# The second layer's blocks kept in the banks of their products, and GpSimd's low parts in smaller operations at named events

**Trace summary.** One profiled execution on the slowest core, in us unless ns is written; L12 is line 12 of the kernel. 1 busy time (PEld: TensorE's weight loads), 2 busy tenths in 40 slices (PEclk: granted clock), 3 DMA queues, 4 the chain that ended last, 5 costly groups with the idle time before them and its releaser, 6 DMA issues.

```text
span 1108.8 us, 17705 instructions
## 1 busy us (share of the span) xinstructions
PE 1020.6 (92%) x5752; PEld 899.5 (81%) x5752; DVE 874.8 (79%) x1753; ACT 596.6 (54%) x1100; POOL 642.9 (58%) x612
## 2 busy tenths in 40 slices
PE   5878999999999999999999989898988989898988
PEld 4657888888888888888999987777877777777877
DVE  7899999999999899993476578777777867677673
ACT  6766665766666567654556544433344434434333
POOL 5659987778887778865576834333242424333340
PEclk9989999999999999999999999899999989899999
DMA  5138888788778978787335301211122121222111
GB/s 189 63 87 234 219 199 201 219 221 212 191 195 220 220 184 209 183 213 192 113 120 207 96 20 38 77 38 63 52 95 76 39 76 38 87 85 67 48 41 74
DMA packets 100699, 144.24 MB, mean 130 GB/s; under 512 B 10624, under 2 KB 72192, under 8 KB 100608
## 3 DMA queue, kind: packets, MB, share of 16 engines
q1 hardware_dynamic: 100608, 143.11, 47.1%
HBM read 102.96 MB, written 4.72 MB: 97 GB/s over the span
## 4 chain that ended last, share of the span: by engine, by line
PE 51%; DVE 27%; issue 10%; ACT 5%; SPq 5%; DMA 2%; DVEq 0%; ACTq 0%
PE shared L777 7%; PE scores L888 7%; PE y_ps L796 6%; PE shared L864 5%; DVE a_sum L1078 5%; PE scores L777 5%; PE scores L696 5%; PE scores L753 4%; PE y_ps L816 4%; DVE scores L972 4%; SPq L599 4%; DVE prob L998 4%; DVE h_sum L1094 3%; PE scores L864 2%; DVE kept L1094 2%
## 5 line engine op out<-in xcount | busy, mean ns | idle before, releaser
L1523 POOL TENSOR_TENSOR o_lo<-o_raw,o_hi 128x1024 fp32r<-128x1024 f32 x24 | 59.9, 2494 | 249.6 <-ACT o_hi L1298 249.6
L1191 ACT ACTIVATE prob<-scores,neg_max 128x576 f32<-128x576 f32 (+1 forms) x160 | 118.5, 741 | 117.1 <-DVE scores L972 111.9
L1311 ACT ACTIVATE gate<-h_sum 128x384 f32<-128x384 f32 x96 | 49.0, 525 | 238.3 <-DVE h_sum L1094 238.3
L1480 POOL TENSOR_TENSOR w_lo<-w_raw,wout_hi 128x512 fp32r<-128x512 f32 x96 | 126.8, 1321 | 36.5 <-ACT wout_hi L1234 36.4
L1473 POOL TENSOR_TENSOR w_lo<-w_raw,win_hi 128x512 fp32r<-128x512 f32 x96 | 129.0, 1344 | 20.5 <-ACT win_hi L1227 16.9
L972 DVE TENSOR_SCALAR_CACHE_REDUCE scores<-scores,consts 128x576 f32<-128x576 f32 (+1 forms) x160 | 129.1, 807 | 13.2 <-PE scores L696 12.5
L1467 POOL TENSOR_SCALAR prob<-prob,row_inv 128x576 f32<-128x576 f32 (+1 forms) x160 | 125.1, 794 | 24.9 <-DVE row_inv L986 24.7
L998 DVE SCALAR_TENSOR_TENSOR prob<-scores,limit,prob 128x576 f32<-128x576 f32 (+1 forms) x160 | 128.3, 808 | 0.7 <-ACT prob L1191 0.3
L1106 DVE TENSOR_TENSOR g_lo<-gate,g_hi 128x384 fp32r<-128x384 f32 x96 | 94.8, 1007 | 36.6 <-ACT g_hi L1319 34.3
L864 PE MATMUL shared<-b_hi,a_hi 128*128 128x384 f32 x192 | 66.5, 347 | 42.6 <-DVE h_sum L1094 42.6
L1012 DVE STREAM_TRANSPOSE blocks<-prob 128x576 f32<-128x576 f32 (+1 forms) x136 | 97.1, 751 | 6.5 <-DMA prob_t<-blocks 6.2
(11 more groups left out here) (149 smaller groups left out, 3008.2 us busy)
## 6 DMA issues: line engine op xcount, KB each, us to landing
w_raw<-slabs SPq DMA_DIRECT2D x94, 512.0 KB, 4.4
a_raw<-twin_in SPq DMA_DIRECT2D x24, 512.0 KB, 4.5
o_raw<-twin_out SPq DMA_DIRECT2D x24, 512.0 KB, 3.6
prob_t<-blocks SPq DMA_DIRECT2D x96, 120.0 KB, 3.1
k_raw<-k SPq DMA_DIRECT2D x32, 288.0 KB, 5.0
q_raw<-q SPq DMA_DIRECT2D x48, 192.0 KB, 4.4
prob_t<-blocks SPq DMA_DIRECT2D x96, 96.0 KB, 3.3
v_sb<-v SPq DMA_DIRECT2D x26, 320.0 KB, 5.1
```

The source lines that it names most:

```text
L1191: nc.scalar.activation(prob[0:m, j % PROBS, :].rearrange("p (a n) -> p a n", a=2), scores[j % 2][0:m, :, 0:HALF], ACT.Exp, bias=neg_max[0: ...
L1480: nc.gpsimd.tensor_tensor(out_of(w_lo, n), out_of(w_raw, n), wout_hi[n % OUT_HI][:].bitcast(F32), ALU.subtract).then_inc(wout_lo_ready, 1)
```

**Timings so far.**

| | before |
|---|---|
| time, median of 3 runs | 1115.77 us (1114.36 to 1116.49) |
| the profiled execution, its time / its span | 1110.57 us / 1108.8 us |
| TensorE (PE) busy | 1020.6 us, 92% |
| VectorE (DVE) busy | 874.8 us, 79% |
| ScalarE (ACT) busy | 596.6 us, 54% |
| GpSimd (POOL) busy | 642.9 us, 58% |
| mean granted TensorE clock | 0.975 |

**Reference program.**

```python
def _attn_ref(q, k, v, tau):               # 4 batches, 8 heads, 576 positions, 64 wide
    scale = 1.0 / np.sqrt(q.shape[-1])
    scores = scale * np.matmul(q, k.transpose(0, 1, 3, 2))
    thresh = np.max(scores, axis=-1, keepdims=True) - tau
    scores = np.where(scores >= thresh, scores, -1000000000.0)
    scores = scores - np.max(scores, axis=-1, keepdims=True)
    attn = np.exp(scores)
    attn = attn / (np.sum(attn, axis=-1, keepdims=True) + 1e-09)
    return np.matmul(attn, v)

def _moe_ref(x, w_in, w_out, s, b):        # 2304 tokens, 512 -> 2048 -> 512
    r = np.maximum(x @ w_in, 0.0)
    return (s * (r * r) + b) @ w_out

def _moe2_ref(x, w_in, w_out):             # the second layer, the same sizes
    h = x @ w_in
    g = h * (1.0 / (1.0 + np.exp(-1.702 * h)))
    return g @ w_out
```

**Modification.** A block is no longer written to SBUF by its sum: the first three blocks of a twin are added up in place in the PSUM bank of their product, the sigmoid and the gate's product read them there, and the bank is free for its next product after the gate's product, not after the sum. The fourth block still goes to SBUF. GpSimd made the low parts of the weights in four operations of a twin (128x1024 for the second matrix, 128x512, 128x256 and 128x1024 for the first); now it makes them in eight of 128x256 or 128x512, in another order, started in three lots: after the sum of the first block, after the sum U3, and after the low part of the second block. TensorE waits for them one by one. ScalarE's high parts of the weights' sums go ahead of the second block's sigmoid.

```diff
@@ -194,6 +195,9 @@
 H_SUMS = 7
 BLOCK_SUM = [H_C11, H_C22, H_C21, H_C12]
 K_P, K_U2, K_U3, K_U4 = range(4)
+
+LOW_ORDER = [A11, T2, T3, T1, A22, T4]
+LOWS = len(LOW_ORDER)
 SUMS = 4
 
 B_FROM = 75
...
@@ -341,7 +345,7 @@
         b_sum.append(sbuf(raw, "b_sum1", [P, SUMS, 2, TOK]))
         raw.close()
         b_sum_lo.append(sbuf(over, "b_sum_lo1", [P, SUMS, 2, TOK], F32R))
-        h_sum = sbuf(over, "h_sum", [P, 2, TOK])
+        h_sum = sbuf(over, "h_sum", [P, TOK])
         gate2 = sbuf(over, "gate2", [P, 2, TOK])
         over.close()
         act_lo = [sbuf(ctx, "act_lo0", [P, DC, HALF_TOKENS], F32R)]
...
@@ -530,6 +534,10 @@
 
             return shared[:, 0:TOK] if x else scores[0][:, 1, 0:TOK]
 
+        def block_at(i):
+
+            return h_sum[:] if i == BLOCK_COUNT - 1 else twin_bank(i == 1)
+
         def b_raw(pair, part):
 
             if part >= S1:
...
@@ -843,7 +851,7 @@
                 pair = d // TWIN_SLABS
                 if n == 0:
                     pe.wait_ge(b_lo_ready, PRODUCT_COUNT * (pair + 1))
-                pe.wait_ge(a_lo_ready, 3 * d + (1 if a in (A11, A12) else 2 if a == A22 else 3))
+                pe.wait_ge(a_lo_ready, LOWS * d + LOW_ORDER.index(A11 if a == A12 else a) + 1)
                 if n == 0 and d == 0:
                     pe.wait_ge(x_ready, TURNS)
                 elif n == 0:
...
@@ -851,11 +859,17 @@
                 elif n == 1 and d == 0:
                     pe.wait_ge(square_ready, STEPS - 2)
                 elif n == 1:
-                    pe.wait_ge(h_summed, H_SUMS * (d - 1) + H_C21 + 1)
+                    pe.wait_ge(gated2, BLOCK_COUNT * (d - 1) + 3)
                 elif n == 2:
                     pe.wait_ge(product_kept, d + 1)
+                elif n == 3:
+                    pe.wait_ge(gated2, BLOCK_COUNT * d + 1)
+                elif n == 4:
+                    pe.wait_ge(h_summed, H_SUMS * d + H_U2 + 1)
+                elif n == 5:
+                    pe.wait_ge(h_summed, H_SUMS * d + H_U3 + 1)
                 else:
-                    pe.wait_ge(h_summed, H_SUMS * d + (H_C11, H_U2, H_U3, H_C22)[n - 3] + 1)
+                    pe.wait_ge(gated2, BLOCK_COUNT * d + 2)
                 for c in range(2):
                     w = slice(c * P, (c + 1) * P)
                     hi, lo = a_hi[:, d % 2, a, w], a_low(d, a)[:, w]
...
@@ -871,8 +885,8 @@
                 pair, e = d // TWIN_SLABS, d % TWIN_SLABS
                 if g == 0:
                     pe.wait_ge(g2_lo_ready, BLOCK_COUNT * d + i + 1)
-                    if i == 0:
-                        pe.wait_ge(o_lo_ready, d + 1)
+                    if i < 2:
+                        pe.wait_ge(o_lo_ready, 2 * d + i + 1)
                 if e == 0 and i < 2:
                     if pair > 0:
                         pe.wait_ge(z_copied, 2 * GROUPS * (pair - 1) + GROUPS * tile + g + 1)
...
@@ -1085,7 +1099,7 @@
 
                 block = n in BLOCK_SUM
                 product, term = ((1, K_P), (2, K_P), (3, K_U2), (4, K_U2), (4, K_U3), (5, K_U4), (6, K_U3))[n]
-                place = h_sum[:, BLOCK_SUM.index(n) % 2, :] if block else kept[:, {H_U2: K_U2, H_U3: K_U3, H_U4: K_U4}[n], :]
+                place = block_at(BLOCK_SUM.index(n)) if block else kept[:, {H_U2: K_U2, H_U3: K_U3, H_U4: K_U4}[n], :]
                 dve.wait_ge(product_ready, PRODUCT_COUNT * d + product + 1)
                 if term == K_P:
                     dve.wait_ge(product_kept, d + 1)
...
@@ -1098,7 +1112,7 @@
 
                 dve.wait_ge(gate2_ready, BLOCK_COUNT * d + i + 1)
                 g = gate2[:, i % 2, :]
-                nc.vector.tensor_tensor(g, h_sum[:, i % 2, :], g, ALU.mult).then_inc(gated2, 1)
+                nc.vector.tensor_tensor(g, block_at(i), g, ALU.mult).then_inc(gated2, 1)
 
             def low_block(d, i):
 
...
@@ -1308,7 +1322,7 @@
                 act_eng.wait_ge(h_summed, H_SUMS * d + BLOCK_SUM[i] + 1)
                 if m >= 2:
                     act_eng.wait_ge(g2_lo_ready, m - 1)
-                nc.scalar.activation(gate2[:, i % 2, :], h_sum[:, i % 2, :], ACT.Sigmoid, scale=ALPHA
+                nc.scalar.activation(gate2[:, i % 2, :], block_at(i), ACT.Sigmoid, scale=ALPHA
                                      ).then_inc(gate2_ready, 1)
 
             def high_block(d, i):
...
@@ -1414,9 +1428,9 @@
                 out_hi(d)
                 if d + 1 < TWINS:
                     a_plain_hi(d + 1)
-                gate_block(d, 1)
                 if d + 1 < TWINS:
                     a_sums_hi(d + 1)
+                gate_block(d, 1)
                 high_block(d, 1)
                 if pair_ends(d - 1):
                     copy_z(d - 1, 0, 0)
...
@@ -1502,37 +1516,45 @@
                     add_eps_pair(2 * beat)
                 if 0 <= s + 1 < STEPS:
                     slab_in_lo(s + 1)
-            def a_low_parts(d):
-
-                pool.wait_ge(a_hi_ready, 3 * d + 1)
+            def a_low_first(d):
+
                 pool.wait_ge(a_sum_ready, SUMS * (d + 1))
+                pool.wait_ge(a_hi_ready, 3 * (d + 1))
                 nc.gpsimd.tensor_tensor(a_lo[:, d % 2, 0, :], a_raw[:, d % 2, 0, :],
                                         a_hi[:, d % 2, A11:A12 + 1, :].rearrange("p n w -> p (n w)").bitcast(F32),
                                         ALU.subtract).then_inc(a_lo_ready, 1)
-                pool.wait_ge(a_hi_ready, 3 * d + 2)
-                nc.gpsimd.tensor_tensor(a_low(d, A22), a_raw[:, d % 2, 1, 2 * P:4 * P],
-                                        a_hi[:, d % 2, A22, :].bitcast(F32), ALU.subtract).then_inc(a_lo_ready, 1)
-                pool.wait_ge(a_hi_ready, 3 * d + 3)
-                nc.gpsimd.tensor_tensor(a_sum_lo[:, d % 2, :, :], a_sum[:, d % 2, :, :],
-                                        a_hi[:, d % 2, T1:T4 + 1, :].bitcast(F32), ALU.subtract
+                a_low_part(d, T2)
+
+            def a_low_part(d, part):
+
+                raw = a_raw[:, d % 2, 1, 2 * P:4 * P] if part == A22 else a_sum[:, d % 2, part - T1, :]
+                nc.gpsimd.tensor_tensor(a_low(d, part), raw, a_hi[:, d % 2, part, :].bitcast(F32), ALU.subtract
                                         ).then_inc(a_lo_ready, 1)
 
-            def out_low(d):
+            def out_low(d, f):
 
                 pool.wait_ge(o_hi_ready, d + 1)
-                nc.gpsimd.tensor_tensor(o_lo[:, d % 2, :, :], o_raw[:, d % 2, :, :],
-                                        o_hi[:, d % 2, :, :].bitcast(F32), ALU.subtract).then_inc(o_lo_ready, 1)
+                nc.gpsimd.tensor_tensor(o_lo[:, d % 2, f, :], o_raw[:, d % 2, f, :],
+                                        o_hi[:, d % 2, f, :].bitcast(F32), ALU.subtract).then_inc(o_lo_ready, 1)
 
             for s in range(FIRST_PURE, STEPS + 1):
                 slab_out_lo(s - 1)
                 if s + 1 < STEPS:
                     slab_in_lo(s + 1)
                 if s == A_FROM + 1:
-                    a_low_parts(0)
+                    a_low_first(0)
             for d in range(TWINS):
-                out_low(d)
+                pool.wait_ge(h_summed, H_SUMS * d + H_C11 + 1)
+                a_low_part(d, T3)
+                a_low_part(d, T1)
+                a_low_part(d, A22)
+                pool.wait_ge(h_summed, H_SUMS * d + H_U3 + 1)
+                a_low_part(d, T4)
+                out_low(d, 0)
+                out_low(d, 1)
                 if d + 1 < TWINS:
-                    a_low_parts(d + 1)
+                    pool.wait_ge(g2_lo_ready, BLOCK_COUNT * d + 2)
+                    a_low_first(d + 1)
 
 
 def slab_row(n):
```

**Forecast.** In the second layer TensorE would set the pace if VectorE let it. Gains of 40 + 5 + 24 = 69 us gave about 1047 us, with restarts 1045 us; range 1035 to 1072 us.

**Outcome.** The edit saved 7.1% of the run time.

The changed kernel takes 1035.95 us (median; 1034.28 to 1039.98), the kernel before beside it 1116.13 us: a ratio of 0.9289, 95% interval 0.9258 to 0.932, or 80 us less. The profiled executions span 1032.9 and 1108.8 us, 75.9 us apart. Up to 641 us the two traces are alike; what was gained was gained in the second layer.

What follows compares the result with a forecast made beforehand.

Steps and rivals of the forecast that it cites:

- The main cause: Second layer: VectorE operations with all operands in SBUF stand still while GpSimd works, so TensorE waits, 40.3 us in all.
- some 4 us: Second layer, each twin: time the change should take out of VectorE's chain, more than TensorE waits there.
- 40 + 5 us: Second layer: TensorE's waits ahead of each next twin's first product, 40 us, plus smaller waits for other sums, about 5 us.
- 22 to 24 us: Twins of the second layer: cost over 430 us of granted clock 0.95 instead of 1.00, most of it expected back.
- a little more: Restart of each twin: possible extra gain beyond the 69 us, taking the forecast from about 1047 to 1045 us.
- What it feared: Each twin: a bank freed only after the gate product stops TensorE by 1.1 us, about 1142 us; chance of slower 0.04.

**Why the prediction was right.**

It said 1045 us, 1035 to 1072, and a faster kernel. The change made it 80 us faster, 1035.95 us, at the low edge of the range.

**The main cause was named rightly.** VectorE's operations that read two operands from SBUF stood still while GpSimd worked. In the kernel before, a 128x256 sum begun 0.14 us after a 2.49 us operation of GpSimd took 2.63 us and ended 0.28 us behind it; in the changed kernel, with GpSimd done, it takes 0.42 us. The prediction showed only this one. The other, in every twin, is the low part right ahead of the twin's last two sums: 2.44 us beside a 2.40 us operation of GpSimd, and 0.92 us in the changed kernel. Together they held up VectorE by 4.1 us in a twin, the "some 4 us" of the prediction, and TensorE stopped behind them for 0.21 us and 1.83 us. With GpSimd's operations cut down to 8 columns from the third twin on, in the old order and with the old banks, the kernel took 1042.5 us and the two stops of each twin were gone: GpSimd's long operations made them, not the order of the work or the banks. The Trainium skill, "SBUF — State Buffer", section "SBUF: two separate sides", says that GpSimd and such an operation of VectorE lock a shared pair of ports against each other for a whole instruction, and that the other one blocks. The trace agrees: with GpSimd's 128x1024 operation cut into two of 128x512, at the same time, the sum took 1.51 us and ended 0.28 us behind the first of the two, and the next sum, held up by the second, took 1.40 us.

**Which part of the change does it.** The prediction gave both parts to one sum and did not say which would do. GpSimd's smaller operations at their new places, with all blocks in SBUF as before, took 1041.3 us, nearly all of the gain, although the gate products then took 0.94 us instead of 0.55 us: TensorE has room at that place. Of this part, the smaller size alone, in the kernel before and at the old times, took 1052.2 us, 63 of the 80 us, mostly by the low part, which fell from 2.44 us to 0.79 us. Only the blocks kept in their products' banks, with GpSimd as before, took 1093.8 us and left both standstills of VectorE as they were (2.62 and 2.45 us).

**The sum, term by term**, over the 22 twins from 659 to 1082 us of the kernel before. The waits of TensorE were put at 40 + 5 us and are 22 times 1.83 and 0.21 us, 44.9 us, and 3.5 us of waits are left, 2.9 us of them at two twins whose weights were loaded late. The clock was put at 22 to 24 us and is 14 stretches of 1.54 us, 21.5 us. What the sum left to "a little more" is the term that was mis-sized: a twin without half clock went from 18.2 to 15.7 us, 2.5 us, of which the two waits are only 2.04 us. The remaining 0.46 us, some 10 us in all, is what TensorE loses around each of the two stops besides the idle time: the first product took 1.30 us from its start behind the long one, the product behind the short one 1.28 us, and both take 1.06 us in an unbroken row, counted from the end of the matmul before. Most of this is that nothing overlaps the end of the last matmul before the stop, and 0.07 us is a slower first matmul. The loss hardly depends on the length: with stops of 1.34 us put into each twin of the changed kernel a twin without half clock took 17.27 us, with 2.26 us 18.19 us, against 15.71 us without stops, so 0.22 us on top of the stop both times. The waits' total alone is not what a stop costs.

**The clock.** The prediction read the stretches at half clock as a result of the stops, from the fact that they follow them. Stops put back into the changed kernel confirm it and narrow it: with stops of 1.34 us in each twin none came back and the kernel took 1075 us, with 1.67 us three (1083 us), with 1.93 us ten (1101 us), with 2.26 us fourteen (1114 us, as slow as the kernel before). It is the single stop that counts, not the idle time in sum over a twin. The kernel with only the blocks kept in their banks shows that from the other side: its stop of 1.83 us was split into one of 0.77 and one of 0.79 us, a twin lasted 18.2 us as before, and one stretch at half clock was left of 14; its whole gain of 20 us is clock. Length alone does not settle it: of 22 stops of 1.83 us in the kernel before 13 were followed by a stretch, of 19 of 1.93 us put in only 8, and why stays open. The Trainium skill, "TensorE: Matmul & The Clock Gate", section "HAM oscillation — how this bites in real kernels", says that a wait between groups of matmuls makes TensorE fall back and start the next group slow; the waits in its example are of 3 to 5 us. In this case's traces the half clock also followed much shorter ones, of 1.83 to 2.26 us, in four to six of ten; behind those of 1.67 us and less the clock stayed up, but for the one stretch where stops of 0.79 and 0.77 us began 2 us apart.

**What it feared did not come.** Banks that come free only after the gate product were to stop TensorE by 1.1 us in the worst case. With the banks changed and GpSimd left as before that did happen, 0.77 us ahead of the seventh product in each twin, because VectorE was late; with GpSimd out of VectorE's way there is room, and what is left is 2.1 us in all.

**The bound now** is TensorE itself: the chain of work that ended last is, in a twin, 15.7 us of its matmuls at 2.4 GHz, with VectorE busy 69% of the time from 700 to 900 us.

**What to carry to other kernels.**

Where an operation of VectorE on SBUF takes several times what its shape takes elsewhere, look for an operation of GpSimd that ends just ahead of it, and first cut that one up: the size of one operation bounds the stop of one operation of VectorE. That pays where what follows on VectorE reads PSUM; in a row of operations on SBUF the next one is held up by the next piece, and GpSimd has to be moved beside VectorE's work from PSUM. Count a stop of TensorE at more than its idle time: here each cost 0.2 us besides, and one in two of those over 1.8 us another 1.5 us by a stretch at half clock. If a stop can't be removed, splitting it in two can be worth nearly as much of the clock as removing it.

**What the runs showed of the hardware that was not expected.**

- VectorE gets in between two GpSimd operations issued back to back, once for each: beside two of 128x512 its first sum took 1.51 us and the next 1.40 us, and GpSimd's pair took 2.81 us. As one operation of 2.49 us it had held up one sum for 2.63 us and left the next at 0.43 us.
- The same idle time of TensorE costs different amounts by how it is cut: one stop of 1.83 us in a twin went with 14 stretches at half clock in 22 twins, two of 0.77 and 0.79 us, usually 4 us apart, with one.
- A stop cost about 0.22 us beyond its idle time, with 1.34 us as with 2.26 us.
- The share of stops with half clock behind them rose over a narrow span of lengths: none of 18 stops of 1.67 us, 8 of 19 of 1.93 us.
